# Attention in steps of four heads, with own PSUM banks to turn q, k and x, and the back keys' values copied inside SBUF

**Profiler page.** How to read it: one execution, slowest core, us unless ns; L and a number is a source line. 1 busy time by engine, 2 the same in 40 slices (tenths; PEclk the granted TensorE clock), 3 DMA queues, 4 the chain that set the end, 5 groups by cost and what they waited for, 6 DMA issues and landing times.

```text
span 1186.0 us, 20683 instructions
## 1 busy us (share of the span) xinstructions
PE 1094.3 (92%) x6936; PEld 799.6 (67%) x6936; DVE 451.5 (38%) x1541; ACT 269.1 (23%) x792; POOL 159.2 (13%) x437
## 2 busy tenths in 40 slices
PE   5999999984899999999999994599999999999995
PEld 3666666664777777777777773477777777777773
DVE  6666666656244444444444446500000001100000
ACT  4656566642111111111111111011111111111110
POOL 2000000000111111111111110012222222222221
PEclk9999999995899999999999997699999999999998
DMA  9965555811115145142323335003525144140110
GB/s 172 195 135 133 126 122 122 313 37 71 36 36 178 44 169 183 38 177 86 126 105 107 113 109 177 18 27 120 183 89 177 35 172 170 41 168 30 37 39 15
DMA packets 142004, 131.34 MB, mean 111 GB/s; under 512 B 104783, under 2 KB 104783, under 8 KB 141840
## 3 DMA queue, kind: packets, MB, share of 16 engines
q1 hardware_dynamic: 125600, 92.29, 26.8%
q0 software_dynamic: 6960, 21.77, 5.5%
q10 hardware_dynamic: 9408, 16.81, 3.9%
HBM read 109.87 MB, written 22.02 MB: 111 GB/s over the span
## 4 chain that ended last, share of the span: by engine, by line
PE 73%; issue 11%; DVE 9%; ACT 3%; DMA 1%; ACTq 0%; POOL 0%; DVEq 0%; POOLq 0%; SPq 0%
PE bank L1224 34%; PE bank L1234 32%; PE bank L1106 4%; ACT probs L699 3%; DVE neg_s L889 3%; PE bank L1206 1%; DVE neg_m L889 1%; PE bank L1177 1%; PE bank L1161 1%; DVE x_raw L849 1%; DVE v_own L999 0%; DVE q_in L1003 0%; ACTq L707 0%; DVE nbias L820 0%; DMA n_words<-in_n_local_dram 0%
## 5 line engine op out<-in xcount | busy, mean ns | idle before, releaser
L1224 PEld LDWEIGHTS bank<-x_gt,w_sb 128*128 128x128 f32 x3648 | 421.3, 194 | 28.7 <-issue 26.3
L1224 PE MATMUL bank<-x_gt,w_sb 128*128 128x128 f32 x3648 | 422.0, 277 | 1.6 <-DVE x_gt L1044 1.6
L1234 PE MATMUL bank<-w_sb,h_t 128*128 128x512 f32 x912 | 400.8, 592 | 0.0
L1234 PEld LDWEIGHTS bank<-w_sb,h_t 128*128 128x128 f32 x912 | 168.8, 190 | 190.8 <-issue 190.8
L757 ACT ACTIVATE h_t<-bank 128x256 f32<-128x256 f32 x228 | 87.1, 382 | 523.9 <-PE bank L1224 523.9
L1055 DVE TENSOR_SCALAR y_sb<-bank,scale_c 128x512 f32<-128x512 f32 x57 | 42.8, 750 | 359.6 <-PE bank L1234 359.6
L568 POOL TENSOR_TENSOR pad_p<-zeros 128x1 f32<-128x1 f32 x196 | 37.3, 190 | 865.0 <-PE bank L1106 472.8
L1044 DVE COPY x_gt<-bank 128x512 f32<-128x512 f32 x59 | 40.8, 692 | 249.2 <-PE bank L1106 249.2
L699 ACT ACTIVATE probs<-neg_s,neg_m 128x256 f32<-128x256 f32 x192 | 96.0, 501 | 95.2 <-DVE neg_m L889 95.2
L1063 DVE CUSTOM_DVE_ANT_0 v_win<-y_sb,nbias 128x512 f32<-128x512 f32 x174 | 108.7, 688 | 1.2
L889 DVE CUSTOM_DVE_ANT_0 neg_s<-bank,nbias 128x256 f32<-128x256 f32 x192 | 73.4, 420 | 56.2 <-issue 41.3
(11 more groups left out here) (166 smaller groups left out, 644.7 us busy)
## 6 DMA issues: line engine op xcount, KB each, us to landing
w_sb<-in_moe_w_dram SPq DMA_DIRECT2D x32, 2048.0 KB, 9.3
y_rows<-y_sb ACTq DMA_DIRECT2D x29, 256.0 KB, 2.0
q_in<-in_q_dram SPq DMA_DIRECT2D x24, 256.0 KB, 4.6
k_in<-in_k_dram SPq DMA_DIRECT2D x24, 256.0 KB, 5.4
v_own<-in_v_dram SPq DMA_DIRECT2D x24, 256.0 KB, 3.3
x_rows<-x_tok ACTq DMA_DIRECT2D x24, 256.0 KB, 4.7
v_win<-in_v_dram SPq DMA_DIRECT2D x24, 192.0 KB, 4.3
nbias<-in_moe_expert_emb_dram ACTq DMA_DIRECT2D x1, 2048.0 KB, 7.3
```

Source lines behind the costliest of these rows:

```text
L1224: m_ = T.matmul(banks[k][:, f * P:(f + 1) * P], w1_sb[:, w1 + c * FF + at:w1 + c * FF + at + P], x_gt[:, c, :], start=(c == 0), stop=(c == ...
L1234: m_ = T.matmul(banks[4][:, :], h_t[:, c, :], w2_sb[:, w2 + c * DM:w2 + (c + 1) * DM], start=(c == 0), stop=(c == FC - 1))
```

**Old kernel.**

- time, median of 3 runs: 1187.87 us (1187.0 to 1188.2)
- profiled execution: its own time: 1188.19 us
- profiled execution: span: 1186.0 us
- TensorE busy over the span: 1094.3 us (92%)
- TensorE busy, 30 to 240 us (attention): 199.2 of 210 us, granted clock 1.00
- VectorE busy, 30 to 240 us: 135.0 of 210 us
- ScalarE busy, 30 to 240 us: 127.7 of 210 us
- share of the 16 DMA engines' time, 30 to 100 us: 0.76
- one attention block on TensorE, keys' turn to keys' turn, from 129.93 us: 10.55 us

**Computes.**

```python
# q, k, v: (4, 8, 768, 64); n_global 8, n_local 96
scores = q @ k.T / sqrt(64)
is_global = key < n_global
is_local = (rel >= 0) & (rel < n_local)            # rel = query - key
keep = is_global | is_local
scores = scores - slopes[h] * where(is_global & ~is_local, n_local, abs(rel))
a = softmax(where(keep, scores, -1e9))
x = (a @ v).transpose(0, 2, 1, 3).reshape(3072, 512)
# first layer: logits = x @ w_gate; e = argmax(logits)
#   x = softmax(logits)[e] * sigmoid(x @ w_output_gate)[e] * relu(x @ w1[e]) @ w2[e]
# second layer: cosine logits / tau with expert_emb; e = argmax(logits)
#   out = softmax(logits)[e] * relu(x @ w1[e]) @ w2[e]
# w1: (8, 512, 1024), w2: (8, 1024, 512) in each layer
```

**Patch.** A step now handles two pairs (four heads), so a block is two steps of the new kind. The order on TensorE is: the four heads' scores, the turns of the next block's keys and queries (in a block's first step), the turns of the last step's probabilities, the turn of x and the gate logits of the block before the last (in a block's second step), and the value products of the step before the last. The scores take two banks of 512 columns, not doubled; probabilities take two banks, sums one, and q, k and x have a bank each (the gate logits use q's). ScalarE always copies the first bank of turned probabilities and VectorE the second. The values of the back and global keys are copied from `v_own` by a DMA inside SBUF; block 0 of a batch uses `v_own` itself. `probs` and `probs_t` are doubled, the second copies lying in buffers of the expert layers. The lines that the change takes away stand in the kernel above; the diff is cut to those that it adds, without the general path and renamed arguments.

```diff
         probs_t = sb("probs_t", [P, 2, 2, 2, P])
         inv_sum = sb("inv_sum", [P, 2, H])
         x_tok = sb("x_tok", [P, 2, DM])
...
         x_g = sb("x_g", [P, DM])
         x_gt = sb("x_gt", [P, KC, P])
         h_t = sb("h_t", [P, FC, P])
...
+        y_two = sb("y_two", [P, 2, DM])
+        y_sb, y_sq = y_two[:, 0, :], y_two[:, 1, :]
+        probs_of = [probs[:, :, :], h_t[:, :, :].rearrange("p (m c) t -> p m (c t)", c=2)]
+        probs_t_of = [probs_t[:, :, :, :, :],
+                      y_two[:, :, :].rearrange("p k (i c t) -> p k i c t", i=2, c=2)]
         y_norm = sb("y_norm", [P, 1])
         gidx = sb("gidx", [P, 1], I32)
...
+        SUPER = STEPS // 2
+        score_banks, prob_banks = banks[0:2], banks[2:4]
+        sum_bank, q_bank, k_bank, x_bank = banks[4], banks[5], banks[6], banks[7]
+        AHEAD = 2
         PIECES = 4
         FPP = FC // PIECES
         def attention_steps(eng, step):
...
+            for u in range(SUPER - AHEAD):
+                step(0, u)
             with eng.Fori(1, B) as b:
...
+                for u in range(-AHEAD, SUPER - AHEAD):
+                    step(b, u)
+            for u in range(SUPER - AHEAD, SUPER + 5):
+                step(B - 1, u)
+        def window_v(j):
+            return v_win[:, j % TPB, :] if j % TPB else v_own[:, 0, :]
         def exists(b, n, last):
...
                 rows = slice(j * P, (j + 1) * P)
...
                 sp.dma_start(heads(q_in[:, j, :]), qv[b, rows]).then_inc(qk_ld[j], 16)
                 sp.dma_start(heads(k_in[:, j, :]), kv[b, rows]).then_inc(qk_ld[j], 16)
...
+            def load_v(b, j):
+                rows = slice(j * P, (j + 1) * P)
+                sp.dma_start(heads(v_own[:, j, :]), vv[b, rows]).then_inc(vo_ld[j], 16)
+            def window_v_copy(b, j):
+                sp.wait_ge(vo_ld[0], 16 * b + 16)
+                sp.wait_ge(vo_ld[j - 1], 16 * b + 16)
+                sp.dma_start(v_win[0:GLOBAL_COLS, j, :], v_own[0:GLOBAL_COLS, 0, :]).then_inc(vw_ld[j], 16)
+                sp.dma_start(v_win[GLOBAL_COLS:P, j, :], v_own[GLOBAL_COLS:P, j - 1, :]).then_inc(vw_ld[j], 16)
             for j in range(TPB):
...
+                load(0, j)
+                load_v(0, j)
+                if j > 0:
+                    window_v_copy(0, j)
             def load_w(layer, e, par):
...
                         sp.wait_ge(q_ps, TPB * b + (j + 1 - TPB + FIRST))
                         sp.wait_ge(k_ps, TPB * b + (j + 1 - TPB + FIRST))
...
+                        load(b, j)
                         sp.wait_ge(pv_done, STEPS * b + (PAIRS * (j + 1) - STEPS + FIRST))
...
+                        for m in range(1, TPB) if j == 0 else [(j + 1) % TPB] if j + 1 < TPB else []:
+                            sp.wait_ge(vw_ld[m], 32 * b + FIRST)
+                        load_v(b, j)
+                        if j > 0:
+                            window_v_copy(b, j)
             with sp.Else():
                 general_loads(sp)
...
+            def step(b, u):
+                j, half = u // 2, u % 2
+                if exists(b, u, SUPER):
+                    for k in range(2):
+                        s = 2 * u + k
+                        for i in range(2):
+                            act.wait_ge(scored, since(2 * STEPS * b + 2 * s + i + 1))
+                            if i == 0:
+                                act.wait_ge(p_ps, since(STEPS * b + s - 3))
+                            e_ = nc.scalar.activation(probs_of[u % 2][:, 2 * k + i, :], neg_s[:, k, i, :], ACT.Exp,
+                                                      bias=neg_m[:, i, s % STEPS:s % STEPS + 1], scale=-1.0,
+                                                      accum_out=row_sum[:, i, s % STEPS:s % STEPS + 1])
+                        e_.then_inc(exp_done, 1)
+                if half == 0 and j + 1 < TPB:
+                    copy_k(b, j + 1)
                     copy_q(b, j + 1)
...
+                t = u - 1
+                if exists(b, t, SUPER):
+                    act.wait_ge(p_ps, since(STEPS * b + 2 * t + 1))
+                    act.wait_ge(pv_done, since(STEPS * b + 2 * (t - 2) + 1))
+                    nc.scalar.activation(probs_t_of[t % 2][:, 0].rearrange("p i c t -> p (i c t)"),
+                                         prob_banks[0][:, :], ACT.Copy).then_inc(pt_done[0], 1)
...
                                 lg_part[:, :, :].rearrange("p h e -> p e h"), AX.X, ALU.add).then_inc(lg_copied, 1)
...
+            def step(b, u):
+                j, half = u // 2, u % 2
+                if half == 0 and exists(b, j - 2, TPB):
+                    take_sums(b, j - 2)
+                if exists(b, u, SUPER):
                     c = 0 if j % TPB == 0 else 1
...
+                    for k in range(2):
+                        s = 2 * u + k
+                        at = s % STEPS
+                        dve.wait_ge(qk_done, since(STEPS * b + 2 * u + 2))
+                        dve.wait_ge(exp_done, since(STEPS * b + s - 1))
+                        V.memset(pad_v[:, at:at + 1], 0.0)
+                        for i in range(2):
+                            V.tensor_tensor_reduce(neg_s[:, k, i, :], score_banks[i][:, k * WIN:(k + 1) * WIN],
+                                                   nbias[:, c, 2 * (2 * half + k) + i, :], 1.0, 3e38, ALU.add, ALU.min,
+                                                   neg_m[:, i, at:at + 1]).then_inc(scored, 1)
+                if isinstance(b, int) and b == 0 and u < 2:
                     bias_table(link_table, 1, k1, scratch[:, 0:WIN], scratch[:, WIN:],
...
+                               (range(0, 4), range(4, H))[u], u == 0)
+                t = u - 1
+                if exists(b, t, SUPER):
+                    dve.wait_ge(p_ps, since(STEPS * b + 2 * t + 2))
+                    dve.wait_ge(pv_done, since(STEPS * b + 2 * (t - 2) + 2))
+                    V.tensor_copy(probs_t_of[t % 2][:, 1].rearrange("p i c t -> p (i c t)"), prob_banks[1][:, :])\
+                        .then_inc(pt_done[1], 1)
+                if half == 0 and exists(b, j - 1, TPB):
+                    invert_sums(b, j - 1)
+                if half == 1 and exists(b, j - 2, TPB):
+                    normalise(b, j - 2)
                     gather_logits(b, j - 2)
...
             def over(ap, *shape):
                 return ap.to_broadcast([P, *shape])
...
             def x_transposes(b, j):
                 pe.wait_ge(xr_done, since(TPB * b + j + 1))
...
+                pe.wait_ge(x_done, since(TPB * b + j))
+                transposes(x_bank, x_raw[:, :, :].rearrange("p a t -> p (a t)")).then_inc(xt_ps, 1)
             def gate_logits(b, j):
...
+                pe.wait_ge(q_done, since(TPB * b + min(j + 3, TPB) if isinstance(b, int) else TPB * b + j + 3))
+                pe.wait_ge(lg_copied, since(TPB * b + j))
                 pe.wait_ge(s_gh, 3)
                 for a in range(PAIRS):
...
+                    m_ = T.matmul(q_bank[:, a * 4 * E:(a + 1) * 4 * E], x_raw[:, a, :],
                                   gates_h[:, a, :, :].rearrange("p i e -> p (i e)"), start=True, stop=True)
                 m_.then_inc(lg_done, 1)
             def q_transposes(b, j):
                 pe.wait_ge(qk_ld[j], 32 * b + 32)
...
+                pe.wait_ge(q_done, since(TPB * b + j))
+                pe.wait_ge(lg_copied, since(TPB * b + j - 3))
+                transposes(q_bank, q_in[:, j, :]).then_inc(q_ps, 1)
             def k_transposes(b, j):
...
+                pe.wait_ge(qk_ld[j], 32 * b + 32)
+                pe.wait_ge(k_done, since(TPB * b + j))
+                transposes(k_bank, k_in[:, j, :]).then_inc(k_ps, 1)
+            def step(b, u):
+                j, half = u // 2, u % 2
+                if exists(b, u, SUPER):
                     pe.wait_ge(q_done, since(TPB * b + j + 1))
                     pe.wait_ge(win_done, since(TPB * b + j + 1))
...
+                    pe.wait_ge(scored, since(2 * STEPS * b + 4 * u))
+                    for k in range(2):
+                        for i in range(2):
+                            rows = slice(i * D, (i + 1) * D)
+                            m_ = T.matmul(score_banks[i][:, k * WIN:(k + 1) * WIN], q_t[rows, j % 2, 2 * half + k, :],
+                                          k_t[rows, j % 2, 2 * half + k, :], start=True, stop=True)
+                        m_.then_inc(qk_done, 1)
+                if half == 0 and j + 1 < TPB:
+                    k_transposes(b, j + 1)
+                    q_transposes(b, j + 1)
+                t = u - 1
+                if exists(b, t, SUPER):
+                    for k in range(2):
+                        pe.wait_ge(exp_done, since(STEPS * b + 2 * t + k + 1))
+                        pe.wait_ge(pt_done[k], since(SUPER * b + t))
+                        transposes(prob_banks[k], probs_of[t % 2][:, 2 * k:2 * k + 2].rearrange("p i c -> p (i c)"))\
+                            .then_inc(p_ps, 1)
```

(88 more changed lines are left out.)

81 lines of the change are left out of this document (13 added, 68 removed).

**Estimate beforehand.** The prediction took TensorE's nearly gapless matmuls in attention to set the pace. It summed 14 us from waits plus 7 from fewer form changes, minus 4 for fill and drain, to 17 us less: 1171 us, range 1161 to 1182.

**Effect.** The kernel now needs 3.1% less time.

The changed kernel took 1150.43 us (median of 4 runs, 1149.39 to 1152.82), beside 1187.43 us for the kernel before on the same chip: a ratio of 0.969, with a 95% interval of 0.967 to 0.971, or 37 us less. The span of the profiled execution is 1147.0 us, against 1186.0.

The account below looks back on a forecast made before the run.

Parts of the forecast that it names:

- The direction: Whole kernel: chance 0.87 of being faster by over 0.2%, 0.05 within 0.2%, 0.08 slower.
- the engine that sets the time: Attention, about 250 us: TensorE sets the pace, one block of eight heads taking 10.55 us, about 0.7 us of it waiting.
- the price of an order: TensorE in attention: groups twice as long save 0.09 us for six fewer form changes a block; 7 of 13 us counted.
- The waits: TensorE before the queries' and x's turns: own banks and a later x turn save 0.5 to 0.7 us a block, 14 us.
- ScalarE's copy: Turned probabilities: fits the step, no cost counted; if late, with score banks freed late, 1 us a block and more, 1192 us.
- the two single score banks: Scores: the next four products wait until VectorE has read them all, 4 times 0.42 us at most; fits the step.
- Fill and drain: Start and end of the pipeline: they grow because it is longer, costing 4 us.
- The copies inside SBUF: Back keys' values: less to load costs or gives nothing, since no transfer holds TensorE in the middle.

Follow-up runs that it names:

- a regrouping in the kernel before: Kernel before, odd steps reordered on TensorE to value products, scores, turned probabilities, then q's or x's turn; 1233.58 us, ratio 1.040.

**Why the prediction was wrong.**

The forecast was 1171 us, 17 us faster; the kernel took 1150.4 us, 37 us faster. The direction and the engine that sets the time were right, one size was far off.

**The main cause of the outcome: fewer groups of matmuls on TensorE that stand apart from their own form.** The form is the shape of a group's weights: 64x128 for the scores, 128x128 for the turns (transposes) and the gate logits, 128x64 for the value products. Each group that isn't joined to one of its own form costs 0.14 to 0.20 us more. At such a border the first weight load of the new form starts together with its first matmul, where inside a form it runs 0.11 us ahead beside the old matmuls; that may be a part of the cost; how it arises no run tells apart. In a block the kernel before has twelve runs of one form from its scores, turned probabilities and value products, and a thirteenth from x's turn, which stands alone between scores and value products; the changed one has six. The seven that go are two of scores, two of turned probabilities, two of value products and that of x: 2 x (0.20 + 0.14 + 0.15) + 0.15 = 1.13 us a block. In 24 blocks these are 27 us, more than any other term of the 37 us.

Two runs put a part of these borders back into the changed kernel, with the same instructions. With turns and value products alternated, four more groups a block cost 0.59 us of TensorE's time (1158.8 us in all, since half of that filled a wait); with the keys' turn put between the scores, two more groups cost 0.36 us, and the later scores another 0.4 us of waiting (1168.0 us in all). The joining at x's turn was priced from the traces only.

The measured block fell from 10.32 to 8.68 us. The sum: 10.32 us, less 0.52 us for the wait on the logits, less 0.27 us for shorter waits before the turns of q and x, less 1.13 us for forms, plus 0.33 us for a new wait, is 8.73 us. 0.05 us is left open.

**The step that failed** was the price of an order. The prediction read: "Four transposes take 0.49 us when other full-height products follow, 0.58 us when the scores follow". It took these 0.09 us for six fewer changes a block, which "would be 13 us", and counted 7 of them, "as the other changes may be cheaper". The price was read at one side of one border. The other side costs too: the keys' turn behind the scores takes 0.50 us, the queries' turn behind it 0.43, so a turn that stands alone costs 0.14 to 0.15 us more and not 0.09. Nor are the other changes cheaper: value products alone cost 0.15 us more and scores 0.20. So the term stood at 7 us where the runs show about 27.

**The waits.** The term was 14 us, from "0.5 to 0.7 us a block". With the wait for the logits alone shortened in the kernel before, it took 1175.9 against 1186.9 us, 11 us less and 0.52 us a block. What own banks for q and x took off beyond that is read from the rows and not from a run of its own: 0.27 us a block, 6 us. Together they make about 0.8 us a block, somewhat more than counted.

**ScalarE's copy.** The prediction saw that ScalarE, with four exponentials and the copies of k and q before its share of the turned probabilities, has "under half a microsecond to spare" in a step of 4.9 us, and put no cost in the sum. The copy holds TensorE up by 0.33 us once a block, 0.33 x 24 = 8 us, which the change gives back. It isn't that ScalarE has too much work: it is idle for 2.12 us before the exponentials, since it starts on them 1.81 us after TensorE starts on the scores, when the first have gone through VectorE, and is then busy for 3.5 us up to the end of the copy, just before the turn that waits for it. The prediction asked whether the work fits into a step, and not when it can start; and the steps became 4.0 and 4.7 us long. When the scores of the second pair came later still, with the keys' turn put between, this wait grew from 0.26 to 0.69 us. VectorE did not hold the two single score banks: in the changed kernel, from 60 to 220 us, the only wait listed for TensorE's matmuls is that for ScalarE's copy.

**Fill and drain.** Counted as 4 us more. The first scores start 1.6 us earlier; at the two ends of attention 1.7 us are lost against 24 full blocks, and routing starts 2.4 us later after attention's last product: 2.5 us more in all.

**The copies inside SBUF** were rightly put at nothing: with the values loaded from DRAM again the kernel took 1151.3 us.

The direction came out right for the reasons given. That the time lay 21 us below the forecast, though, is one term at a quarter of its size; the terms for waits, for ScalarE and for the ends were off by 5, 8 and 1.5 us, and in part cancel out.

**What to carry to other kernels.**

Where TensorE runs with hardly a gap, count the changes of the weights' shape, and price one by comparing a group alone with two in a row, start to start, on both sides of the border. A wait can hide in such a distance too: look whether the group starts just after another engine's instruction ends. Put groups of one shape together, but give first to the other engines what they need longest, and see that a buffer lies between one block's last products and the next one's first: a regrouping in the kernel before that ignored this made it 4% slower, with 1.6 us of waiting in most blocks as the largest part. When the engine that sets the time gets faster, check the chains that had a little to spare, and by when they can start, not only by how busy they are.

**What the runs showed of the hardware that was not expected.**

A change of weight shape costs even where the matmul count and sizes are the same: 0.20 us for each group of scores more, 0.14 us for turns, 0.15 us for value products, at a granted clock of 1.00. Between groups of the same shape it costs nothing that the timeline shows: in the changed kernel the four turns of q behind those of k, and the four of x behind turned probabilities, take 0.43 to 0.44 us, 0.11 us each, as inside a group, though semaphore waits that are already met stand between them.

Where waits of 1.6 to 1.9 us came back in most blocks, the clock fell too. When the order inside a step was cut up, TensorE was busy 34.3 of 40 us by its records (120 to 160 us) and the granted clock was 0.76, a mix of its levels 1.2 and 2.4 GHz; in the changed kernel with waits of 0.26 us a block it stayed at 1.00 from 40 to 200 us. The waits, the borders and the clock together made that order 148 us slower than the changed kernel. With the other misplaced order, in the kernel before, the granted clock was 1.00 from 40 to 120 us and 0.96, 0.94 and 0.89 in the three stretches of 40 us behind that, while the wait for `x_raw` came back in nearly every block; no run shows why the clock fell only late there.
